# Attention, slot experts and a gated layer in one kernel: order and homes of the expert weight loads changed, one dummy matmul block removed

### What does this kernel compute?

```python
# 1. attention: 4 batches, 8 heads, 512 local + 32 global tokens, head_dim 64
s_ll = where(abs(pos[:, None] - pos[None, :]) <= 32, scale * q_l @ k_l.T, -1e9)
out_l = softmax([scale * q_l @ k_g.T, s_ll]) @ [v_g, v_l]
out_g = softmax(scale * q_g @ [k_g, k_l].T) @ [v_g, v_l]
x = [out_g, out_l]                       # 2304 rows of 512

# 2. eight experts with four slots each
logits = x @ phi                         # 2304 x 32
slot_input = softmax(logits, axis=0).T @ x
slot_out[e] = relu(slot_input[e] @ w1[e]) @ w2[e]   # w1[e] 512x1024, w2[e] 1024x512
x = softmax(logits, axis=1) @ slot_out

# 3. gated layer
h = x @ w_in                             # 512 x 2048
out = (h - tanh(h)) @ w_out              # 2048 x 512
```

### What does the change do?

Buffers: a buffer `w2_front` of 8 KB per partition, at the end of the home of w2 3, takes chunks 0 to 3 of w2[4]; `slotT`, `soT` and `hidT1` move to places that other buffers have left. Loads: w1 5 waits for a unit of the last batch; the first global rows of that batch are spread behind w1 5 and not ahead of w1 4; w2 4 to 7 are loaded in halves (8 KB per partition and load) and not in quarters, the first half of w2[4] after `slot_in`; the last piece of w_out waits for the second layer, because `hidT1` now lies in its home. TensorE: one `stay_awake` block between `slot_in` and `fold` is left out, and the second layer reads w2[4]'s first chunks from `w2_front`.

```diff
--- before.py
+++ after.py
@@ -96,7 +96,9 @@
         slabC = [C0 + 4 * SLAB * n for n in range(7)]
         mask_at = at[0] + 4 * C_MASK
         cst = place("cst", [P, C_END], F32)
+        phi_at = at[0]
         phi_sb = place("phi_sb", [P, 4, 32], F32)
+        xg_at = at[0]
         xg = [place(f"xg{n}", [P, D], F32) for n in range(2)]
         warm = place("warm", [P, 2], F32)
         region = at[0]
@@ -152,12 +154,14 @@
         at[0] = X0
         cTh = place("cTh", [P, NT * P], F32R)
         cT = place("cT", [P, NT * P], F32R)
+        at[0] = X0 + 4 * SLAB
+        w2_front = place("w2_front", [P, 4, DM], F32)
         slots = place("slots", [P, DM], F32)
-        slotT = place("slotT", [P, 4, 32], F32)
+        slotT = place("slotT", [P, 4, 32], F32, xg_at)
         hid = place("hid", [P, FE], F32)
-        hidT = [place(f"hidT{n}", [P, 8, P], F32) for n in range(2)]
+        hidT = [place("hidT0", [P, 8, P], F32), place("hidT1", [P, 8, P], F32, slabB[3] + 4 * SLAB - 32 * P)]
         so = slots
-        soT = place("soT", [P, 4, 32], F32)
+        soT = place("soT", [P, 4, 32], F32, phi_at)
         front = place("front", [P, DM], F32, mask_at)
         xT_last = place("xT_last", [P, 4, P], F32, mask_at)
 
@@ -380,10 +384,11 @@
                 spread_global(i, 1)
 
             load_w1(sp, 3, w1_loaded, w1s[3][:])
-            spread_global(NB, 0)
             sp.wait_ge(scores_ready, U * (NB + 1))
             load_w1(sp, 4, w1_each_loaded[4], w1s[4][:])
+            sp.wait_ge(weighed_ready, U * NB + GQ[0] + 1)
             load_w1(sp, 5, w1_each_loaded[5], w1s[5][:])
+            spread_global(NB, 0)
             spread_global(NB, 1)
             load_w1(sp, 6, w1_each_loaded[6], w1s[6][:])
             for half in range(2):
@@ -392,13 +397,15 @@
                 sp.dma_start(w1s[7][:, c], w1[7, :, c]).then_inc(w1_each_loaded[7], 16)
             sp.wait_ge(front_in_ready, 1)
             load_w2(sp, 3, w2_loaded, w2s[3][:])
-
-            for part in range(4):
-                c = slice(2 * part, 2 * part + 2)
-                sp.wait_ge(*((w1_part_used, part + 1) if part < 3 else (hidden_ready, 1)))
-                for e in range(4, NE):
+            sp.wait_ge(slot_in_ready, 1)
+            sp.dma_start(w2_front[:], w2[4].rearrange("(p c) d -> p c d", c=8)[:, 0:4]).then_inc(w2_half_loaded[0], 16)
+
+            for half in range(2):
+                c = slice(4 * half, 4 * half + 4)
+                sp.wait_ge(*((hidden_ready, 1) if half else (w1_part_used, 2)))
+                for e in range(4 if half else 5, NE):
                     sp.dma_start(w2s[e][:, c], w2[e].rearrange("(p c) d -> p c d", c=8)[:, c]
-                                 ).then_inc(w2_half_loaded[part // 2], 16)
+                                 ).then_inc(w2_half_loaded[half], 16)
 
             def load_win(n):
                 sp.dma_start(win[n][:], w_in[n]).then_inc(win_loaded[n], 16)
@@ -408,6 +415,8 @@
                 load_win(n)
             sp.dma_start(wout[:, 0], w_out[:, 0]).then_inc(wout_first_loaded, 16)
             for first, last in ((1, 4), (4, 8), (8, 12), (12, NC)):
+                if last == NC:
+                    sp.wait_ge(slot_out_ready, 2)
                 sp.dma_start(wout[:, first:last], w_out[:, first:last]).then_inc(wout_loaded[first // 4], 16)
 
 
@@ -696,7 +705,6 @@
             slot_in(0, FRONT_BANK, *BLOCKS[0])
             slot_in(1, REST_BANK, *BLOCKS[1])
             pe.wait_ge(w1_loaded, 64)
-            stay_awake(1, 1, w1s[0][:, 0, :])
 
             def fold(src, src_ready, dst_banks, s):
 
@@ -751,6 +759,9 @@
                     mm = pe.transpose(cols(TURNED_BANK[g], P, P * c), hv[:, c, :], ident)
                 mm.then_inc(hiddenT_ready, 1)
 
+            def w2_rows(e, c):
+                return w2_front[:, c, :] if e == 4 and c < 4 else w2s[e][:, c, :]
+
             def second_layer(g, half):
 
                 if half == 0:
@@ -759,11 +770,11 @@
                 if g == 0:
                     pe.wait_ge(w2_loaded, 64)
                 else:
-                    pe.wait_ge(w2_half_loaded[half], 128)
+                    pe.wait_ge(w2_half_loaded[half], 64)
                 for c in range(4 * half, 4 * half + 4):
                     for j in range(4):
                         mm = pe.matmul(ps[32 * j:32 * j + 32, 5, :], hidT[g][:, c, 32 * j:32 * j + 32],
-                                       w2s[4 * g + j][:, c, :], start=(g == 0 and c == 0),
+                                       w2_rows(4 * g + j, c), start=(g == 0 and c == 0),
                                        stop=(g == 1 and c == 7))
                 if half:
                     mm.then_inc(slot_out_ready, 1)
```

### What does the profiler show before the change?

One profiled execution on the slowest core, in us unless ns is written; L12 is line 12 of the kernel. 1 busy time (PEld: TensorE's weight loads), 2 busy tenths in 40 slices (PEclk: granted clock), 3 DMA queues, 4 the chain that ended last, 5 costly groups with the idle time before them and its releaser, 6 DMA issues.

```text
span 318.1 us, 7838 instructions
## 1 busy us (share of the span) xinstructions
PE 307.5 (97%) x2987; PEld 219.9 (69%) x2987; DVE 211.8 (67%) x443; ACT 139.0 (44%) x293; POOL 65.4 (21%) x62
## 2 busy tenths in 40 slices
PE   7899999999999999999998999999999999999995
PEld 3577777777777885334234888778888888888883
DVE  3888988988889566621258877475566656566672
ACT  1466666766666642111137554343324232532431
POOL 0533433434335001000007964000000000000000
PEclk9999999999999999999999999999999999999999
DMA  7999999999999699999999000030003000300202
GB/s 221 394 386 344 351 365 411 371 383 387 373 397 323 251 396 372 374 363 415 420 415 419 32 2 0 1 132 2 0 0 134 0 0 0 135 1 0 99 2 74
DMA packets 18032, 69.56 MB, mean 219 GB/s; under 512 B 4176, under 2 KB 5712, under 8 KB 14416
## 3 DMA queue, kind: packets, MB, share of 16 engines
q1 hardware_dynamic: 18000, 69.14, 57.5%
HBM read 64.41 MB, written 4.46 MB: 216 GB/s over the span
## 4 chain that ended last, share of the span: by engine, by line
PE 76%; DMA 8%; DVE 7%; issue 4%; SPq 1%; ACT 1%; POOL 1%; DVEq 0%; ACTq 0%; POOLq 0%; PEldq 0%
PE ps L834 18%; PE ps L837 18%; DMA win<-moe_w_in 6%; PE ps L540 6%; PE ps L585 5%; PE ps L737 4%; PE ps L809 4%; DVE sc L1089 3%; PE ps L577 3%; PE ps L556 3%; PE ps L596 2%; PE ps L531 2%; PE ps L550 2%; DMA cst<-consts 2%; PE ps L571 2%
## 5 line engine op out<-in xcount | busy, mean ns | idle before, releaser
L837 PE MATMUL ps<-wlo,gg 128*128 128x512 f32 x204 | 80.5, 395 | 0.0
L834 PE MATMUL ps<-whi,gg 128*128 128x512 f32 x204 | 80.3, 393 | 0.0
L1293 DVE SCALAR_TENSOR_TENSOR nt<-uu,ps 128x512 f32<-128x512 f32 (+2 forms) x80 | 48.4, 607 | 47.5 <-ACT uu L996 47.1
L996 ACT ACTIVATE uu<-ps 128x512 f32<-128x512 f32 (+2 forms) x80 | 42.9, 538 | 83.5 <-PE ps L809 77.0
L447 POOL TENSOR_TENSOR sc<-sc,mx 128x640 f32<-128x640 f32 x32 | 40.1, 1253 | 54.0 <-DVE mx L1094 54.0
L1304 DVE TENSOR_TENSOR gg<-nt,ps 128x512 fp32r<-128x512 f32 (+2 forms) x80 | 47.9, 601 | 0.1
L834 PEld LDWEIGHTS ps<-whi,gg 128*128 128x128 f32 x204 | 38.4, 188 | 8.8
L837 PEld LDWEIGHTS ps<-wlo,gg 128*128 128x128 f32 x204 | 38.3, 188 | 8.0
L1089 DVE TENSOR_TENSOR sc<-ps,cst 128x640 f32<-128x640 f32 x32 | 26.2, 820 | 7.1 <-PE ps L540 3.7
L809 PE MATMUL ps<-cT,Pst 128*128 128x512 f32 (+2 forms) x80 | 28.9, 362 | 0.1
L585 PEld LDWEIGHTS ps<-vv,eT 128*64 128x64 f32 x512 | 18.7, 136 | 13.4 <-issue 11.0
(11 more groups left out here) (130 smaller groups left out, 381.1 us busy)
## 6 DMA issues: line engine op xcount, KB each, us to landing
w<-moe_w SPq DMA_DIRECT2D x11, 2048.0 KB, 11.0
vv<-v_t SPq DMA_DIRECT2D x8, 1170.0 KB, 7.5
w<-moe_w SPq DMA_DIRECT2D x16, 512.0 KB, 11.0
kT<-k_t SPq DMA_DIRECT2D x16, 416.0 KB, 5.9
out<-oo SPq DMA_DIRECT2D x17, 256.0 KB, 2.2
qT<-q_t SPq DMA_DIRECT2D x16, 256.0 KB, 7.4
win<-moe_w_in SPq DMA_DIRECT2D x4, 1024.0 KB, 18.1
wout<-moe_w_out SPq DMA_DIRECT2D x3, 1024.0 KB, 22.7
```

Of the source, the lines that this page charges most:

```text
L834: pe.matmul(o, g, hi, start=(c == 0), stop=False)
L837: mm = pe.matmul(o, g, lo, start=False, stop=(c == NC - 1))
L996: nc.scalar.activation(uu[c % 2][:, 0:width], cols(h_bank(i, c), width), ACT.Square, scale=(1.0 / 3) ** 0.5).then_inc(square_ready, 1)
L1293: nc.vector.scalar_tensor_tensor(out=nt[c % 2][:, 0:width], in0=uu[c % 2][:, 0:width], scalar=1.0, in1=cols(h_bank(i, c), width), op0=ALU. ...
```

### How fast was the old version?

| what | value |
|---|---|
| median of 3 runs | 320.29 us (319.95 to 322.51) |
| profiled execution, own time | 319.94 us |
| its span in the trace | 318.1 us |
| TensorE (PE) busy | 307.5 us, 97% of the span |
| VectorE (DVE), ScalarE (ACT), GpSimd (POOL) busy | 211.8, 139.0, 65.4 us |
| mean granted TensorE clock | 0.998 of full speed |
| moved by DMA | 69.56 MB, mean 219 GB/s |

### Did it help?

Run time went down by 0.51%.

| | kernel before | changed kernel |
|---|---|---|
| median of 21 runs | 321.0 us | 319.5 us |
| lowest and highest | 319.41, 326.06 us | 318.14, 320.76 us |
| profiled execution, own time | 319.94 us | 320.27 us |
| its span | 318.1 us | 318.4 us |

The ratio of the times is 0.9949, with a 95% interval of 0.993 to 0.9967: 1.1 to 2.2 us came off.

A forecast was written before the change was run, and what follows sets the result against it. The prediction took the kernel as bound almost evenly by gapless TensorE work and a weight stream barely later. It summed 0.3 us (dummy block) and 0.6 us (w_in wait) to 0.9 us, predicting 319.2 us, range 317.9 to 320.5.

The forecast's parts named there:

- the earlier weight stream: Behind slot_in, the 8 KB home fills 132:140, worth 1.3 us of stream; larger pieces may add something.
- w_in 1.5 to 2.5 us earlier: Weight stream at w_in: the estimate of how much earlier it comes, called more than TensorE can use.
- dummy block: TensorE between slot_in and fold: the block spans 1.13 us, but VectorE's slots come late, so about 0.3 us comes off.
- The order of the loads: Load queue: the hole at about 103 to 106.5 us closes, reopens behind the last global rows; at most some 0.5 us gained.
- the only wait of TensorE for weights is 0.78 us: TensorE at the last quarter of w_in: its sole wait for weights, 0.78 us, goes; everything behind shifts as it is.
- What was given back: Before the first main matmul: part of the 0.78 us returns as a wait for ScalarE and VectorE; 0.6 us counted as gain.

### Why was the prediction right in its range and what its sum missed?

The prediction gave 319.2 us with 317.9 to 320.5 as its range, and a gain of 0.9 us; measured were 319.5 us against 321.0 before, a ratio of 0.9949 (0.993 to 0.9967). The time lies in the range, and the earlier weight stream is the mechanism that the prediction named. Its sum came out near the traces partly by luck, as told below.

**The main cause.** TensorE no longer waits for the weights it needs last in the expert part and first in the gated layer, because these weights arrive earlier. Two parts of the change do it. The home of 8 KB (`w2_front`) lets half of w2[4] load right behind `slot_in`, the matmuls that gather the slots. The halves load the rest of w2 4 to 7 in pieces of 1 MB and not of 512 KB. In 132:140 us, behind `slot_in`, the queue moved 403 GB/s in the changed kernel, 349 before, and 315 with both undone.

With both undone and all the rest of the change kept, the kernel took 320.99 us, 1.0003 of the kernel before (0.9973 to 1.0033), and TensorE waited 1.18 us for w2 and 0.78 us for w_in. With the home alone undone the ratio was 0.9966 (0.994 to 0.9993), with the halves alone undone 0.9966 too (0.9947 to 0.9985). In their traces the first main matmul (the first of the product with w_out) came 0.26 and 0.09 us later than in the changed kernel, against 2.0 us with both undone: each alone keeps most of the gain.

The prediction had w_in 1.5 to 2.5 us earlier. The last quarter of w_in was issued at 147.42 us and landed 20.36 us later before the change, which is 39.5 us after the end of `slot_in`. In the changed kernel it was issued at 147.85 and landed 19.0 us later, 37.1 us after `slot_in`: 2.4 us earlier. TensorE came to it 38.1 us after `slot_in`, so 1.0 us of this is slack.

**Where the time between `slot_in` and the first main matmul went**, 43.40 against 42.39 us in the profiled executions, by the starts of the same instructions (a spread is a pair of matmuls that add up the parts of the product with w_in):

| stretch | before | changed | less | predicted |
|---|---|---|---|---|
| `slot_in` to first layer (dummy block) | 1.79 | 1.60 | 0.19 | 0.3 |
| second layer of experts 4 to 7 (w2's second half) | 7.18 | 7.01 | 0.17 | none |
| w_in parts 0 to 2 (third quarter) | 3.02 | 2.74 | 0.28 | none |
| first spread to first main matmul (last quarter) | 5.33 | 4.97 | 0.36 | 0.6 |

**The dummy block**, predicted at 0.3 us, is worth 0.19 us in the changed kernel. Without it the fold, which transposes the gathered slots, began 0.68 us after `slot_in` and not 0.90, and then it stood behind VectorE's slots. With the block alone put back the first layer began 1.79 us after `slot_in` again, and the kernel took 319.11 us, 0.9946 of before; with the block alone taken out of the kernel before, the time was 0.9999 of it (0.9965 to 1.0032).

**The order of the loads**, predicted to move a hole in the queue and gain at most 0.5 us of stream, did just that: the hole went from 104:106 (21 GB/s) to 116:118 (34 GB/s), and with the old order put back w_in landed 37.4 us after `slot_in` and not 37.1, and the time was 0.9925 of before (0.9895 to 0.9956), no worse than with the new.

**The step that failed** is "the only wait of TensorE for weights is 0.78 us". It was read from the idle time ahead of TensorE's matmuls. The list of waits of the weight loads showed two more in the kernel before, 0.9 us for w2 and 1.0 of the 2.2 us for w_in, of which 0.45 us reached the matmuls. So the matmuls' idle time alone shows too little: 7.25 us of matmuls stand in the trace of before without a gap, where the same work took 7.01 us in the changed kernel. By the Trainium skill (Perfetto Trace Analysis, section Tensor Engine Instruction) the end of a matmul in the profile is worked out from its size and not observed, and weight loads may be pulled ahead of matmuls in flight. The traces agree with the first of these in that the wait of 0.9 us stands with the weight loads and no gap with the matmuls.

**What was given back** was also mis-sized, the other way. Of the visible wait of 0.78 us the prediction counted 0.6 as gain. The last part of w_in started 0.84 us earlier behind the first spread, but the next matmul needs `Pst`, the finished product with w_in, from ScalarE and VectorE and took 0.62 us longer to come, and 0.14 came back at the first main matmul: 0.36 us. So 0.45 us were missing from the sum, and 0.35 us too much stood in it (0.11 for the block and 0.24 here). The errors nearly cancel, so a sum of 0.9 stood close to the 1.01 us of the traces for partly wrong reasons.

**The rest.** The ratio says 1.1 to 2.2 us, and the traces show 1.0. The granted clock doesn't account for the difference in the medians. Among executions whose mean granted clock was 0.999 or more, 27 of the kernel before, taken beside the later kernels, have a median of 320.29 us and ten of the changed kernel one of 319.15: 1.1 us. But those of the kernel before reach from 318.8 to 323.6 us and those of the changed kernel from 318.1 to 319.6, so what the ratio shows beyond the 1.0 us of the traces lies mostly in the upper half of the spread.

The runs hint at why. Two traces whose queues run the same program, the changed kernel with and without the dummy block, had w_in landed 38.1 and 37.1 us after `slot_in`; the block explains 0.2 us of it, since the gates of the loads move with it. So the landing differs by some 0.8 us from one execution to the next. A stream that is already late passes that on, and one with slack doesn't. The middle halves of the runs fit: 320.2 to 321.6 us for the kernel before without its dummy block and 320.5 to 321.7 with home and halves undone, 319.2 to 320.5 with the home alone undone, where TensorE waited 0.67 us for w_in, but 319.0 to 319.9 for the changed kernel and 318.7 to 319.2 with the old order of loads. This is a reading of few traces and not shown by a run that sets the landing time. The other difference, 0.6 us in the tail of the profiled kernel before, is not part of the change: GpSimd's pause of 6.44 us ahead of its last reduction there was 5.7 to 5.95 us in all seven traces since, also in the two whose stream was as late as before.

**Left open:** why with both undone the trace is 1 us worse than the kernel before (44.41 against 43.40 us), though the times are equal. The hole at 116:118, which the new order leaves there, is not most of it: from 96 to 132 us the two queues moved 340 and 344 GB/s, which is 0.3 us of stream, and in 132:140 they moved 315 and 349 GB/s, which is 0.7 us, while the DMA engines count as busy for 0.95 of that stretch in both. Why the rate was lower there one execution can't tell.

### What carries over to other kernels?

Where a load queue and an engine end almost together, ask how much slack the queue has, not how long the engine waits in one trace: here the one visible wait was 0.78 us, and the whole change was worth 1.1 to 2.2 us. A second remedy on top of the first moved the first main matmul by only 0.09 or 0.26 us in the traces. Read the waits of the weight loads beside those of the matmuls, since 0.9 and 1.0 us of waiting for weights stood only there. Before a hole in a queue is closed, look at which later gate will reopen it: here the hole moved from 104:106 to 116:118, and no run shows a gain from it.

### What did the runs show of the hardware?

The size of a load told little of its rate. In 140:147.4, where w2 4 to 7 and then w_in are loaded, the four kernels with halves (1 MB, 8 KB per partition) moved 413 to 426 GB/s and the four with quarters (512 KB, 4 KB per partition) 387 to 416. The means, 422 and 402, are 5% apart. The Trainium skill (Perfetto Trace Analysis, section DMA Optimizations) says that batching small transfers into larger ones, as from 2 KB to 4 KB or 8 KB, can improve throughput dramatically; no run here loads these weights in pieces of 2 KB, and the step from 4 KB to 8 KB gave these 5%.

The load queue held 422 GB/s for 12.6 us, from 147.4 to 160 us, in the changed kernel:

```profile
147.40:160.00 12.60, 12.60 (x116) 4.70 (x112) 2.77 (x5) 1.73 (x3) 0.00 (x0) 1.00 1.01 422
```

The Trainium skill (DMA: Bandwidth & Descriptors, section Where 436 GB/s comes from) has the memory side binding such transfers at about 358 GB/s, a core's share of it, and gives 435 for the SBUF ports; a transfer measured at 425 GB/s it calls near the second. This trace of one core stands there too, above the 358.

In two of the eight profiled executions TensorE's granted clock fell at the start, to 0.60 and 0.54 of full speed in 12:14 and 14:16 us in one and to 0.65 and 0.50 in the other. 1.2 GHz is 0.5, so part of these 4 us ran at 1.2 and the rest at 2.4 GHz. In 8:12 us TensorE had been busy for 2.38 and 2.36 us in these two and had stood idle for the rest; in the other six the clock stayed at 1.00 in all these stretches. `slot_in` ended at 129.70 and 129.82 us in the two and at 128.24 to 129.21 in the others. These ends lie up to 1.6 us apart, more than most effects told of here, so the comparisons above begin at `slot_in`.
